# Slot logits with phi as the loaded operand, 14 slot parts loaded before attention ends, and GpSimd clearing the score tiles that hold two sequences

**Profiler page.** The page is one execution under the profiler, slowest core; times in us unless marked ns, Lnnn a source line. Parts: engine busy times, 40 slices in busy tenths (PEclk is TensorE's granted clock), DMA queues, the critical chain, the costliest instruction groups (busy, mean ns, idle before and its releaser), DMA issues.

```text
span 1007.0 us, 23404 instructions
## 1 busy us (share of the span) xinstructions
PE 983.9 (98%) x8667; PEld 911.0 (90%) x8667; DVE 734.5 (73%) x2032; ACT 575.5 (57%) x1365; POOL 622.1 (62%) x531
## 2 busy tenths in 40 slices
PE   7999999799999999999999999999999999999998
PEld 5788773268999999999999999999999999999998
DVE  7877753448887778777776787688678777787775
ACT  7677741244567666646664666466647554755542
POOL 5444430024587659756975688478848874978443
PEclk9999999899999999999999999999999999999999
DMA  5677339940200220021004000400120022000111
GB/s 194 228 267 287 98 121 400 408 160 2 84 2 1 85 85 1 2 95 75 2 1 144 26 2 17 152 1 2 71 98 2 1 85 85 2 1 24 62 44 64
DMA packets 36880, 87.57 MB, mean 87 GB/s; under 512 B 2976, under 2 KB 2976, under 8 KB 36768
## 3 DMA queue, kind: packets, MB, share of 16 engines
q1 hardware_dynamic: 36768, 86.07, 23.4%
HBM read 81.35 MB, written 4.72 MB: 85 GB/s over the span
## 4 chain that ended last, share of the span: by engine, by line
PE 87%; DVE 6%; DMA 4%; issue 2%; ACT 1%; SPq 0%; POOL 0%; ACTq 0%; DVEq 0%
PE bank L791 21%; PE bank L793 21%; PE bank L795 21%; PE bank L751 7%; PE bank L574 3%; PE bank L584 3%; PE bank L603 3%; PE bank L690 2%; DMA mid_raw<-slot_w_in 2%; DMA late_raw<-slot_w_in 2%; PE bank L621 1%; PE bank L734 1%; DVE acc L1309 1%; PE bank L615 1%; DVE s_sum L1220 1%
## 5 line engine op out<-in xcount | busy, mean ns | idle before, releaser
L500 POOL TENSOR_TENSOR s_split<-s_sum,s_split 128x512 fp32r<-128x512 f32 x288 | 367.7, 1296 | 191.7 <-ACT s_split L927 189.0
L1309 DVE SCALAR_TENSOR_TENSOR acc<-bank,gate_now,acc 128x256 f32<-128x256 f32 x441 | 222.5, 515 | 147.4 <-PE bank L795 146.6
L927 ACT ACTIVATE s_split<-s_sum 128x512 fp32r<-128x512 f32 x288 | 181.5, 632 | 255.5 <-DVE s_sum L1220 139.0
L791 PE MATMUL bank<-t_split,s_split 128*128 128x256 f32 x1008 | 280.9, 279 | 3.4 <-DVE acc L1309 3.0
L793 PE MATMUL bank<-t_split,s_split 128*128 128x256 f32 x1008 | 279.0, 277 | 0.0
L795 PE MATMUL bank<-t_split,s_split 128*128 128x256 f32 x1008 | 278.9, 277 | 0.0
L791 PEld LDWEIGHTS bank<-t_split,s_split 128*128 128x128 f32 x1008 | 189.2, 188 | 8.2 <-DVE acc L1309 4.2
L795 PEld LDWEIGHTS bank<-t_split,s_split 128*128 128x128 f32 x1008 | 189.8, 188 | 0.0
L793 PEld LDWEIGHTS bank<-t_split,s_split 128*128 128x128 f32 x1008 | 189.3, 188 | 0.0
L791 PE MATMUL bank<-t_split,a 128*128 128x256 f32 x576 | 161.0, 280 | 0.0
L793 PE MATMUL bank<-t_split,a 128*128 128x256 f32 x576 | 159.7, 277 | 0.0
(11 more groups left out here) (182 smaller groups left out, 1978.0 us busy)
## 6 DMA issues: line engine op xcount, KB each, us to landing
raw<-big_w_in SPq DMA_DIRECT2D x15, 2048.0 KB, 8.3
slot_raw<-slot_w_in SPq DMA_DIRECT2D x14, 1024.0 KB, 9.0
mid_raw<-slot_w_in SPq DMA_DIRECT2D x6, 1024.0 KB, 9.6
early_raw<-slot_w_in SPq DMA_DIRECT2D x6, 1024.0 KB, 11.9
late_raw<-slot_w_in SPq DMA_DIRECT2D x6, 1024.0 KB, 11.6
q_ring<-q_tiles SPq DMA_DIRECT2D x18, 256.0 KB, 5.2
k_ring<-k_tiles SPq DMA_DIRECT2D x18, 256.0 KB, 5.4
v_ring<-v_rows SPq DMA_DIRECT2D x18, 256.0 KB, 2.6
```

The costliest lines, as they stand in the source:

```text
L500: pool.tensor_tensor(s_split[:, i, 1, :, :], s_sum[:, i, :, :], s_split[:, i, 0, :, :].bitcast(F32), ALU.subtract)\
L791: pe.matmul(to, left[:, 0, f, :], t_place(parity, k, 0)[:, f, :], start=(f == 0 and k in FRESH), stop=False, skip_group_check=k not in FRESH)
L927: act.activation(s_split[:, i, 0, :, :], s_sum[:, i, :, :], ACT.Copy).then_inc(s_hi_ready, 1)
L1309: done = dve.scalar_tensor_tensor(out=to, in0=got, scalar=gate, in1=to, op0=ALU.mult, op1=ALU.add)
```

**Starting point.**

| | us |
|---|---|
| three runs | 1008.5, 1008.89, 1011.05 (median 1008.89) |
| profiled execution, time / span | 1008.78 / 1007.0 |
| TensorE, VectorE, ScalarE, GpSimd busy | 983.9, 734.5, 575.5, 622.1 |
| chain of waits, by engine | TensorE 87%, VectorE 6%, DMA 4%, issue 2% |
| chain, DMA by tile | mid_raw 2%, late_raw 2% |

**Reference program.**

```python
def _attn_ref(q, k, v):
    scores = scale * q @ k.T + bias             # bias: -slope * |rel|
    mask = (rel >= 0) & (rel < 128)             # else -1e9
    attn = exp(scores - max); attn /= attn.sum(-1) + 1e-9
    return attn @ v                             # x: [2304, 512]

def _moe_ref(x, phi, w1, w2):                   # 8 experts, 4 slots each
    logits = x @ phi                            # [2304, 32]
    d = exp(logits - logits.max(0)); d /= d.sum(0) + 1e-9
    slot_input = d.T @ x                        # [32, 512]
    for e in range(E):
        h = maximum(slot_input[e] @ w1[e], 0.0) # w1[e]: 512 x 1024
        slot_out[e] = h @ w2[e]                 # w2[e]: 1024 x 512
    c = exp(logits - logits.max(1)); c /= c.sum(1) + 1e-9
    return c @ slot_out

def _moe2_ref(x, w_gate, w1, w2):               # 8 experts over all rows
    P = sinkhorn(exp(x @ w_gate - max))         # 8 rounds
    for e in range(E):
        out += P[:, e:e + 1] * (maximum(x @ w1[e], 0.0) @ w2[e])
```

**Patch.** Memory is laid out anew: one buffer (`first_raw`) and one mid buffer more, shorter rings for q and k, no `comb4`, and `hid_wide` over `disp` and `si_wide`, so that it is cleared after the 16th part. Twelve parts are issued during attention's tiles, part 12 when all scores are made and part 13 when all are read; parts from 14 on wait for the last probs*v quad. w2 of the first dense expert goes out behind part 26 and waits for 18 used parts. The logits of 17 tiles are made as four products with phi loaded, into four groups of 32 partitions, copied, and summed by one product with `fold`; the last tile is made as before. The combine weights are transposed by four products of 32 columns per tile instead of one transpose of a copy in four. GpSimd, not VectorE, fills the masked regions of tiles with two sequences.

```diff
-    Q_RING = 3
-    K_RING = 4
+    Q_RING = 2
+    K_RING = 3
...
-    MID_RAW = 3
-    EARLY_RAW = 3
+    MID_RAW = 4
+    EARLY_RAW = 4
     LATE_RAW = 4
-    PREFETCHED = RAW_RING + MID_RAW
+    PREFETCHED = 1 + RAW_RING + MID_RAW
...
-    SKIPPED = 2
+    W2_LATE = 2
...
-        return n if n < BUFFERS else n - BUFFERS if n - BUFFERS < FIRST_LATE else n - BUFFERS + SKIPPED
+        return n if n < BUFFERS else n - BUFFERS + 1
...
+        def fold_tile_due(g):
+            return (g - 7) // 2 if g >= 7 and g % 2 and (g - 7) // 2 < TILES - 1 else None
...
                 if n == PREFETCHED:
+                    sp.wait_ge(scores_ready, HEADS * TILES)
+                if n == PREFETCHED + 1:
+                    sp.wait_ge(scores_read, GROUP_HEADS * QUADS)
+                if n == PREFETCHED + 2:
                     sp.wait_ge(pv_ready, QUADS)
...
                 if n == W2_FIRST_AFTER:
-                    sp.wait_ge(part_used, FIRST_LATE + SKIPPED)
+                    sp.wait_ge(part_used, FIRST_LATE + W2_LATE)
                     sp.dma_start(w2_first[:, :, :], rows_first(moe_w2[0])).then_inc(w2_loaded, 16)
...
+            def mask_quad(g):
+                if g >= SCORE_RING:
+                    pool.wait_ge(probs_t_ready, GROUP_PAIRS * (g - SCORE_RING + 1))
+                pool.wait_ge(probs_scaled, GROUP_PAIRS * (g - 1))
+                rows, cols = (slice(P // 2, P), slice(0, P + P // 2)) if g // 2 % PERIOD == MIXED else (slice(0, P), slice(0, P // 2))
+                for n in range(GROUP_HEADS):
+                    last = pool.memset(scores[rows, g % SCORE_RING, n, cols], -MASKED)
+                last.then_inc(masked, 1)
+                pool.wait_ge(masked, masked_quads(g))
...
             pool.memset(si_wide[:, :, :], 0.0).then_inc(wide_zeroed, 1)
+            pool.wait_ge(part_used, PARTS // 2)
             pool.memset(hid_wide[:, :, :], 0.0).then_inc(wide_zeroed, 1)
...
-            def slot_logits(t):
+            def slot_parts_of(t):
                 pe.wait_ge(x_written, t + 1)
                 for j in range(DT):
-                    last = pe.matmul(bank[7][:, 0:SLOTS], x_t[:, j, :], phi_sb[:, j, :],
+                    last = pe.matmul(bank[7][j * SLOTS:(j + 1) * SLOTS, 0:P], phi_sb[:, j, :], x_t[:, j, :], start=True, stop=True)
+                last.then_inc(parts_ready, 1)
+
+            def fold_parts(t):
+                pe.wait_ge(parts_copied, t + 1)
+                pe.matmul(bank[7][:, P:P + SLOTS], slot_parts[:, :], fold[:, :], start=True, stop=True).then_inc(logits_ready, 1)
...
                 if g < QUADS:
                     score_quad(g)
+                if fold_tile_due(g) is not None:
+                    fold_parts(fold_tile_due(g))
...
                 for t in range(4 * g, min(4 * g + 4, TILES)):
-                    last = pe.transpose(bank[g % 2][:, (t % 4) * P:(t % 4 + 1) * P],
-                                        comb4[:, t, :, :].rearrange("p a s -> p (a s)"), ident[:, :])
+                    for a in range(GROUPS):
+                        last = pe.matmul(bank[g % 2][a * SLOTS:(a + 1) * SLOTS, (t % 4) * P:(t % 4 + 1) * P], soft[:, t, :], ident[:, :],
+                                         start=True, stop=True)
...
-            act.wait_ge(part_used, BUFFERS + RAW_RING)
             for i in MADE_ORDER:
+                act.wait_ge(part_used, BUFFERS + min(i + 2, RAW_RING))
                 weight_hi(0, 0, i, w2_first, first=True)
...
-                    if t % PERIOD == MIXED + 1:
-                        dve.memset(scores[:, r, n, 0:P // 2], -MASKED)
...
-                        dve.memset(scores[P // 2:P, r, n, 0:P + P // 2], -MASKED)
...
+            def copy_parts(t):
+                dve.wait_ge(parts_ready, t + 1)
+                if t:
+                    dve.wait_ge(logits_ready, t)
+                dve.tensor_copy(slot_parts[:, :], bank[7][:, 0:P]).then_inc(parts_copied, 1)
...
                 if g < QUADS:
                     bias_pair(g, 0)
+                if fold_tile_due(g) is not None:
+                    copy_logits(fold_tile_due(g))
                 if 0 <= g - 1 < QUADS:
                     invert_sums(g - 1)
...
-            dve.tensor_copy(comb4[:, :, :, :], soft[:, :, :].unsqueeze(2).to_broadcast([P, TILES, 4, SLOTS])).then_inc(soft_vec, 1)
```

More of the change, by code:

```diff
@@ L109, in attention_then_two_moes @@
     ZERO_PITCH = DIAG * E
-    assert D * F // P == 2 * PART and GROUPS * 512 == PART and BUFFERS < PARTS <= 2 * BUFFERS - SKIPPED
+    assert D * F // P == 2 * PART and GROUPS * 512 == PART and BUFFERS < PARTS < BUFFERS + FIRST_LATE
     TP = TILES // 2
@@ L161, in attention_then_two_moes @@
         ones = sb("ones", [P, P])
+        with ExitStack() as stack:
+            first_raw = tensor_maker(stack)("first_raw", [P, PART])
         c_stack = sb("c_stack", [P, TILES * P], F32R)
@@ L190, in attention_then_two_moes @@
         SOFT_AT = EARLY_RAW * PART
-        SI_AT = SOFT_AT + 3648
-        HID_AT = SI_AT + DT * ZERO_PITCH
-        LOGITS_AT = HID_AT + FT * ZERO_PITCH + 256
+        WIDE_AT = SOFT_AT + 768
+        SI_AT = WIDE_AT + TILES * SLOTS
+        LOGITS_AT = 12608
         MID_AT = LOGITS_AT + TILES * SLOTS
@@ L199, in attention_then_two_moes @@
         END = RAW_AT + RAW_RING * PART
-        q_ring, k_ring, v_ring, scores, bias, probs_t, x_t, phi_sb, neg_max, row_sum, inv_sum = place(
+        q_ring, k_ring, bias, v_ring, scores, probs_t, x_t, phi_sb, slot_parts, neg_max, row_sum, inv_sum = place(
             0, LOGITS_AT,
-            ("q_ring", [P, Q_RING, HEAD_PAIRS, P]), ("k_ring", [P, K_RING, HEAD_PAIRS, P]), ("v_ring", [P, V_RING, D]),
-            ("scores", [P, SCORE_RING, GROUP_HEADS, 2 * P]), ("bias", [P, HEADS, 2 * P]),
-            ("probs_t", [P, PROBS_T_RING, GROUP_PAIRS, 4, P]), ("x_t", [P, DT, P]), ("phi_sb", [P, DT, SLOTS]),
+            ("q_ring", [P, Q_RING, HEAD_PAIRS, P]), ("k_ring", [P, K_RING, HEAD_PAIRS, P]), ("bias", [P, HEADS, 2 * P]),
+            ("v_ring", [P, V_RING, D]), ("scores", [P, SCORE_RING, GROUP_HEADS, 2 * P]),
+            ("probs_t", [P, PROBS_T_RING, GROUP_PAIRS, 4, P]), ("x_t", [P, DT, P]), ("phi_sb", [P, DT, SLOTS]), ("slot_parts", [P, P]),
@@ L207, in attention_then_two_moes @@
             ("neg_max", [P, SCORE_RING, GROUP_HEADS]), ("row_sum", [P, SCORE_RING, GROUP_HEADS]), ("inv_sum", [P, SCORE_RING, 2, GROUP_HEADS]))
+        assert Q_RING * HEAD_PAIRS * P + K_RING * HEAD_PAIRS * P >= PART
+        assert Q_RING * HEAD_PAIRS * P + K_RING * HEAD_PAIRS * P + HEADS * 2 * P >= 2 * PART
         logits, = place(LOGITS_AT, MID_AT, ("logits", [P, TILES, SLOTS]))
         x, = place(X_AT, ROWS_END, ("x", [P, TILES, D]))
-        slot_raw = place(RAW_AT, END, *[(f"slot_raw{i}", [P, PART]) for i in range(RAW_RING)])
+        slot_raw = [first_raw]
@@ L211, in attention_then_two_moes @@
+        slot_raw = slot_raw + place(RAW_AT, END, *[(f"slot_raw{i}", [P, PART]) for i in range(RAW_RING)])
         slot_raw = slot_raw + place(MID_AT, X_AT, *[(f"mid_raw{i}", [P, PART]) for i in range(MID_RAW)])
         rel, outside = x[:, TILES - 1, 0:2 * P], x[:, TILES - 1, 2 * P:4 * P]
-        soft, disp, comb4, stat_t, stat_s, col_max, col_inv, diag = place(
-            SOFT_AT, SI_AT,
-            ("soft", [P, TILES, SLOTS]), ("disp", [P, TILES, SLOTS]), ("comb4", [P, TILES, 4, SLOTS]),
+        soft, stat_t, stat_s, col_max, col_inv, diag = place(
+            SOFT_AT, WIDE_AT,
+            ("soft", [P, TILES, SLOTS]),
@@ L219, in attention_then_two_moes @@
             ("stat_t", [P, 2, TILES]), ("stat_s", [P, 3, SLOTS]),
             ("col_max", [SLOTS, 1]), ("col_inv", [P, 1]), ("diag", [SLOTS, SLOTS]))
-        si_wide, = place(SI_AT, HID_AT, ("si_wide", [P, DT, ZERO_PITCH]))
-        hid_wide, = place(HID_AT, LOGITS_AT, ("hid_wide", [P, FT, ZERO_PITCH]))
+        disp, = place(WIDE_AT, SI_AT, ("disp", [P, TILES, SLOTS]))
+        si_wide, = place(SI_AT, LOGITS_AT, ("si_wide", [P, DT, ZERO_PITCH]))
+        hid_wide, = place(WIDE_AT, LOGITS_AT, ("hid_wide", [P, FT, ZERO_PITCH]))
@@ L264, in attention_then_two_moes @@
         x_written = sem("x_written")
+        masked = sem("masked")
+        parts_ready = sem("parts_ready")
+        parts_copied = sem("parts_copied")
         logits_ready = sem("logits_ready")
@@ L384, in logits_tile_due, with masked_quads, has_mask @@
             return (g - 6) // 2 if g >= 6 and g % 2 == 0 and (g - 6) // 2 < TILES else None
+        def fold_tile_due(g):
+            return (g - 7) // 2 if g >= 7 and g % 2 and (g - 7) // 2 < TILES - 1 else None
+        def masked_quads(g):
+            return 2 * (2 * (g // 2 // PERIOD) + (g // 2 % PERIOD > MIXED)) + g % 2 + 1 if has_mask(g) else None
+        def has_mask(g):
+            return g // 2 % PERIOD in (MIXED, MIXED + 1)
         def over_experts(engine, body):
@@ L480, in _ @@
             pool.wait_ge(consts_ready, 6)
+            def mask_quad(g):
[7 more added lines that the diff above has]
```

(35 more changed lines are left out.)

**Predicted.** The prediction took TensorE to bound attention and the slot weights' transfers to bound the stretch after it, with the expert stage unchanged. It summed 1008.9 - 4 (attention) - 4.5 (transfers) to about 1000 us, range 995 to 1005.

**Effect.** The edit saved 1.3% of the run time.

The changed kernel took 996.31 us (median of 4 runs, 995.1 to 997.56) against 1008.95 us (4 runs, 1008.5 to 1011.05): ratio 0.9871, interval 0.9852 to 0.9889, so 12.6 us less. The profiled execution has a span of 994.6 us against 1007.0.

What follows compares the result with a forecast made beforehand.

Steps and rivals of the forecast that it cites:

- the way from there to the last slot part: After attention, up to the last slot part: end at 204 instead of 208.5 us, a gain of 4 to 5 us.
- the masks: In attention: no saving counted; GpSimd's masks named only as a possible cause of TensorE waiting at each tile.
- TensorE limits attention: In attention: the chain of waits goes from one TensorE group to the next, so TensorE is the limit.
- the cheaper logits: Slot logits in attention: 0.25 to 0.35 us saved on each of 17 tiles, less VectorE's delay: 4 us.
- The four products: Slot logits with phi loaded, in four column groups: 0.25 us per tile, where eight records had cost 0.81.
- the fold: Slot logits in attention: adds two records like the old ones, 0.2 to 0.3 us per tile.
- four of 24 units: Transfers after attention: 18 parts and w2 left instead of 22 and w2, so 4 units, 10 us less.
- w2 leave near 181: Transfers after attention: w2 waits for 18 used parts and leaves near 181 us, its queue run dry.
- the last part start 23 us later: After w2 leaves: w2 and five parts take 7 units, 18 us, plus 5 us of issue and landing.
- the combine products: TensorE's work among the slot parts after attention: the 32-column comb products add 2 us.
- GpSimd's late clearing: Slot stage after attention: the clearing hides behind the hidden fold, which itself was put at 3 us.
- The risk that shorter q and k rings hold TensorE up: Attention: rings and GpSimd's masks delay TensorE over 0.8 us per tile (14 in all); with w2's late split, 1013 us; slower 0.06.

**Why the prediction was right, and where its parts were off.**

The forecast was 1000 us (995 to 1005), 8.5 us saved; measured were 996.3 and 12.6 us. Direction and range held, and so did the two places where time was to be won. In the traces attention ended 5.5 us sooner (4 forecast), and the way from there to the last slot part was 6.9 us shorter, 60.5 instead of 67.4 (4.5 forecast). That attention came so near is in part luck: the logits gave less than the forecast, and the masks, which it had at nothing, gave the rest.

The main causes of the measured outcome are three: two more slot parts loaded during attention (4.2 us: 1000.94 with ten loaded, 996.75 with twelve), the logits with phi loaded (3.7 us when put alone into the kernel before, 1004.35 against 1008.05), and the masks taken from VectorE (3.1 us alone, 1004.99 against 1008.05). The pair of parts sent at the last scores adds 0.4 us. Together 11.4 of 12.6 us; each is uncertain by 1 to 1.5 us, and where the last 1.2 us come from is not shown.

- The prediction said that TensorE limits attention and that the cheaper logits save 4 us there. The mechanism was right, the size a little high: attention from its ninth quad on was 3.0 us shorter with the new logits alone, 2.4 beside the new masks. The four products took 0.36 us where 0.25 was forecast, the fold 0.34 where 0.2 to 0.3 was, and the transposes behind it gave 0.11 back, 0.22 us per ordinary tile.
- The size that was off is the masks', which the sum had at nothing and the text only as a risk, if GpSimd came late. The statement that TensorE is the limit came from ordinary tiles. In the two tiles of 18 that hold two sequences VectorE was: its 0.22 us memsets stood on the chain of waits between one head's reduction and the next, and three quads took 13.55 us there. With the masks on GpSimd alone VectorE left the chain, three quads took 11.65, attention was 3.8 us shorter and the whole 3.1. In the changed kernel VectorE is back on the chain in these two tiles (6 us each), with the copies that the new logits give it; three quads take 11.80 us there against 10.71 in ordinary tiles.
- The prediction said that four of 24 units leave the queue's busy time, 10 us, but that half comes back since w2 waits for 18 used parts. The net gain of 4 to 5 us was right (4.2 + 0.4), the mechanism only partly. What took most of the early pair's 5 us was a gap that was not foreseen: the last of the parts behind the pair land on x, and while TensorE still used x the queue carried 33 GB/s for 3 us (419 with the pair held back).
- It had w2 leave near 181 us, or 177 with attention 4 us shorter, and the last part start 23 us later. The 23 us held (173.05 to 196.1); w2 left 4 us sooner. Attention, 5.5 us shorter and not 4, gave 1.5 us of that, the clock behind attention 1.1, and the combine products, cheaper than forecast, 0.8. In a variant with small unused products in TensorE's gaps, issuing w2 another 3.7 us sooner (168.3 instead of 172.0), by moving other work of TensorE back, did not bring its split forward at all (181.67 and 181.57): there the queue is the limit.
- It had the combine products at 2 us more. They added 0.87 - 0.59 = 0.28 us per group of four tiles, 1.2 us in all.
- It had GpSimd's late clearing hidden behind the hidden fold, and it is (2.02 us of memset, from 166.78 us, done before the fold's result was there).
- Not in the sum: between attention's end and the first slot part the changed kernel took 13.3 us at full clock, where the kernel before took 14.4 with the clock at half for 3.5 us. It is not the change's doing: two variants with the same code there, only w2 issued later, had the clock at half and took 16 us. Filling TensorE's gaps there with small unused products in the kernel before gave it the 1.1 us in that stretch and no time in the whole (1009.15 against 1008.62). Whether it is worth anything in the changed kernel was not shown apart.
- The risk that shorter q and k rings hold TensorE up did not show as a wait in attention's steady part. They were not tried alone.

The Trainium skill, on the page TensorEngine Tiling (Array Packing), section Theoretical Speedup, gives "Up to 4×" where a dimension is at most 32. The trace agrees with the direction and stays well under that bound: eight records of the 32-column products took 0.36 us against 0.81 for the loaded 128 columns, 2.2 times, and the fold (0.34 us) takes most of that back.

**What to carry to other kernels.**

Ask of every kind of tile which engine limits it: a chain read from ordinary tiles hid that VectorE limited two of 18, and that was worth as much as the operation that the chain named. Ask again after the change: VectorE still limits these two, by some 1.1 us each. Transfers sent early only pay as far as the next wait in the same queue, here for x; look for that wait before counting units. Compare stages from a point behind the start of an execution: attention's end moved by up to 1.3 us between kernels with the same attention code, its length from the ninth quad by less than 0.1. And value a part of a change by adding it alone to the old kernel as well: taken out of the new one, the logits seemed worth 0.8 us and the masks 1.5, alone in the old kernel 3.7 and 3.1.

**What the runs showed of the hardware.**

TensorE's granted clock moved with small gaps. In the changed kernel the fold of the hidden rows has gaps of 0.72 and 0.52 us, in a stretch (166 to 170 us) in which PE was busy 2.77 of 4 us; the stretch 170 to 174 us behind it had a granted clock of 0.57, near the lower of its two levels (1.2 GHz; the higher is 2.4), and 16 products on four parts took 5.34 us. With six small unused products in the gaps the clock was 1.00 and they took 3.64 us. The Trainium skill says on the page TensorE: Matmul & The Clock Gate, section What's actually happening, that "the default state is throttled, and activity releases the throttle"; by that rule filling gaps is the cure, and the two traces agree (0.57 and 1.00). The kernel with the products in the gaps still fell to 0.59 at 185 to 188 us, behind a wait of 3.01 us for a part.

Whether the clock falls depends on more than the code at hand. With the old logits in the changed kernel, and so attention 3 us later, the same fold with the same gaps left it at 1.00 from 140 to 200 us, and the four parts took 1.7 us less. Executions of one kernel differ too: the changed kernel's four runs had mean clocks of 0.994 to 0.998, and the one at 0.998 was the fastest (995.1 us). So it is not shown that the early edit alone kept the clock up 30 us later; that needs more traces of each kernel. The four runs of the kernel with products in these gaps and in those at attention's end spread over 0.5 us and the unfilled one's over 2.5, which fits, on few runs.
